# Gathered rows as 512 B strips, turned by 32x32 blocks on VectorE instead of by identity products on TensorE

## The diff under test

From slot 4 on, a gathered row comes as four strips of 512 B: partition 32*j + t receives strip j of the rows of tokens 4*t to 4*t + 3, by four indirect DMAs. Two loads from the table replace one (four record sets to each of 128 partitions, and the records themselves in the new token order), and a small addition on POOL forms the strip numbers. One DVE transpose by 32x32 blocks writes the turned tile xt in SBUF, from which ACT and DVE make xh and xl. The host permutes the columns of w_out and the rows of the gate weights to match. Slots 0 to 3 keep the gather of whole rows and the identity products, which now read with a stride of four elements. The first stage also writes a fourth word into each record.

```diff
+STRIPED = 4
...
+        strips_in = [sb(f"strip_rec{i}", [P, 4 * REC], i32) for i in range(4)]
+        strip_row = [sb(f"strip_row{i}", [P, 4], i32) for i in range(2)]
+        strip_no = sb("strip_no", [P, 1], i32)
+        id_x4 = sb("id_x4", [P, UN], i32)
+        xt = sb("xt", [P, DM], f32)
+
+        def striped(n):
+
+            return not (isinstance(n, int) and n < STRIPED)
+
+        def rounds(c, u, ring):
+
+            return (c - 1) * (4 // ring) + u // ring + 1
...
             def gathered(x):
 
-                transposed(S_ps, [x[:, kk * P:(kk + 1) * P] for kk in range(KD)], ident[:, :]).then_inc(tx_tp, 1)
+                blocks_x = x.rearrange("p (d k) -> p k d", k=KD)
+                transposed(S_ps, [blocks_x[:, kk, :] for kk in range(KD)], ident[:, :]).then_inc(tx_tp, 1)
...
-                if has(1) and not first_late:
+                if has(1) and not first_late and not striped(s + 1):
                     next_rows()
...
             def rows(s):
 
-                act.wait_ge(tx_tp, s + 1)
-                copy(xh[:, :, :], quad(S_ps), tx_hi)
+                if striped(s):
+                    act.wait_ge(m1, s)
+                    act.wait_ge(xt_d, s - STRIPED + 1)
+                    copy(xh[:, :, :], quad(xt), tx_hi)
+                else:
+                    act.wait_ge(tx_tp, s + 1)
+                    copy(xh[:, :, :], quad(S_ps), tx_hi)
...
+                dve.tensor_copy(rec[:, :, 3], id_x4[:, :])
...
-                less(xl[:, :, :], quad(S_ps), xh[:, :, :], tx_lo)
+                if striped(s):
+                    less(xl[:, :, :], quad(xt), xh[:, :, :], tx_lo)
+                else:
+                    less(xl[:, :, :], quad(S_ps), xh[:, :, :], tx_lo)
+
+            def turn_strips(c, u):
+
+                n = c * 4 + u
+                dve.wait_ge(strips_got[u % 2], rounds(c, u, 2) * 64)
+                dve.wait_ge(tx_hi, n)
+                dve.wait_ge(tx_lo, n)
+                dve.transpose(xt[:, :].rearrange("p (k g t) -> p g k t", k=KD, g=4),
+                              xg[u % 2].rearrange("p (g f k) -> p g k f", g=4, k=KD)).then_inc(xt_d, 1)
...
                     hidden(s - 1)
+                    if has(1) and striped(s + 1):
+                        turn_strips(c, u + 1)
                     relu(s)
...
                 base = pool.value_load(i_base[0:1, bass.ds(c * 4 + u - TABLED, 1)], min_val=0, max_val=TROWS - P)
-                pool.dma_start(slot_rec[u % 4][:, :], table[bass.ds(base, P), :]).then_inc(rec_in[u % 4], 16)
+                rows = table[bass.ds(base, P), :]
+                if striped(c * 4 + u):
+                    if not (isinstance(c, int) and c <= 1) or isinstance(c, int) and c == 1 and u >= 4:
+                        wait_alone(pool, row_set, c * 4 + u - 4 - STRIPED + 1, passed)
+                    four = rows.rearrange("(t g) r -> t (g r)", g=4)
+                    pool.dma_start(strips_in[u % 4][:, :], four.unsqueeze(0).to_broadcast([4, P // 4, 4 * REC])).then_inc(strip_rec_in[u % 4], 16)
+                    pool.dma_start(slot_rec[u % 4][:, :], rows.rearrange("(t g) r -> g t r", g=4)).then_inc(rec_in[u % 4], 16)
+                else:
+                    pool.dma_start(slot_rec[u % 4][:, :], rows).then_inc(rec_in[u % 4], 16)
+
+            def gather_strips(c, u):
+
+                n, b = c * 4 + u, u % 2
+                wait_alone(pool, strip_rec_in[u % 4], rounds(c, u, 4) * 16, passed)
+                if not (isinstance(n, int) and n < STRIPED + 2):
+                    wait_alone(pool, strips_got[b], (rounds(c, u, 2) - 1) * 64, passed)
+                    wait_alone(pool, xt_d, n - 2 - STRIPED + 1, passed)
+                else:
+                    wait_alone(pool, tx_tp, n - 1, passed)
+                four = strips_in[u % 4][:, :].rearrange("p (g r) -> p g r", g=4)
+                pool.tensor_tensor(strip_row[b][:, :], four[:, :, 3], strip_no[:, :].to_broadcast([P, 4]), ALU.add).then_inc(row_set, 1)
+                wait_alone(pool, row_set, n - STRIPED + 1, passed)
+                strips = x2d.rearrange("r (j e) -> (r j) e", j=4)
+                for g in range(4):
+                    pool.indirect_dma_start(xg[b][:, g * P:(g + 1) * P], None, strips,
+                                            bass.IndirectOffsetOnAxis(ap=strip_row[b][:, g:g + 1].bitcast(u32), axis=0)).then_inc(strips_got[b], 16)
 
             def gather(c, u):
 
+                if striped(c * 4 + u):
+                    gather_strips(c, u)
+                    return
                 wait_alone(pool, rec_in[u % 4], uses(c, u, 4) * 16, passed)
...
+    gates = gates.reshape(KD, P, 2 * NE).transpose(1, 0, 2)
+    laid["moe_w_out"] = inputs["moe_w_out"].reshape(FF, KD, P).transpose(0, 2, 1).reshape(FF, DM)
```

More of the change, by code:

```diff
@@ L238, in build @@
         xg_in = [sem(f"xg_in{i}") for i in range(2)]
+        strips_got = [sem(f"strips_got{i}") for i in range(2)]
+        strip_rec_in = [sem(f"strip_rec_in{i}") for i in range(4)]
+        row_set, xt_d = sems("row_set xt_d")
         tx_tp, tx_hi, tx_lo, m1, h0_ev, h1_ev = sems("tx_tp tx_hi tx_lo m1 h0_ev h1_ev")
@@ L1205, in places @@
                 dve.tensor_copy(rec[:, :, 1], id_out[:, :])
+                dve.tensor_copy(rec[:, :, 3], id_x4[:, :])
                 link(dve.reciprocal(rec[:, :, 2].bitcast(f32), r_dd[:, :]))
                 dve.tensor_scalar(id_x2[:, :], id_x2[:, :], float(UN * P), None, ALU.add)
+                dve.tensor_scalar(id_x4[:, :], id_x4[:, :], float(4 * UN * P), None, ALU.add)
                 dve.tensor_scalar(id_out[:, :], id_out[:, :], float(CH), None, ALU.add).then_inc(rt_rec, 1)
@@ L1213, in _ @@
             dve.wait_ge(consts, 3)
+            for j in range(4):
+                dve.memset(strip_no[j * 32:(j + 1) * 32, :], j)
             for e in range(NE):
@@ L1384, in _ @@
             pool.memset(pad[:, :, 0:1], 0)
-            pool.memset(pad[:, :, 1:REC], TOK).then_inc(padset, 1)
+            pool.memset(pad[:, :, 1:REC - 1], TOK)
+            pool.memset(pad[:, :, REC - 1:REC], 0).then_inc(padset, 1)
             pool.memset(rec[:, :, :], 0)
@@ L1394, in _ @@
             pool.iota(id_x2[:, :], [[P, UN]], base=1, channel_multiplier=1)
+            pool.iota(id_x4[:, :], [[4 * P, UN]], base=4, channel_multiplier=4)
             pool.iota(id_out[:, :], [[2 * S, UN]], base=0, channel_multiplier=1)
@@ L1519, in slot @@
                     load_rec(c, u + 3)
+            pool.wait_ge(consts, 4)
             pool.wait_ge(bases_set, 1)
```

## What the kernel has to compute

```python
def reference(**kwargs):                       # 4608 tokens, d_model 512
    attn_out = _attn_ref(q, k, v)              # softmax attention in chunks of 64
    x = attn_out.transpose(0, 2, 1, 3).reshape(B * S, H * D)
    x = _moe_ref(x, w_in, w_out, g_ln)         # dense layer, 512 -> 1024 -> 512
    # _moe2_ref: 8 experts, one for each token
    e_idx = np.argmax(x @ w_gate, axis=1)
    for e in range(E):
        mask = e_idx == e
        h = np.maximum(x[mask] @ w1[e], 0.0)
        ye = h @ w2[e]
        out[mask] = gate_w[mask, None] * eom[mask, e, None] * ye
```

## Baseline

| what | value |
|---|---|
| time, median of 3 runs (us) | 1029.69 (1028.4 to 1031.38) |
| span of the profiled execution (us) | 1027.2 |
| PE busy | 1010.6 us (98%) |
| DVE busy | 551.4 us (54%) |
| ACT busy | 396.3 us (39%) |
| POOL busy | 250.7 us (24%) |
| chain that ended last, share on PE | 94% |
| queue q0 (software, POOL's DMAs) | 9248 packets, 20.70 MB, 6.3% of 16 engines |
| queue q1 (hardware, SyncE's and ACT's DMAs) | 32000 packets, 75.28 MB, 22.1% |

### One profiled run, no edit

One profiled execution on the slowest core, in us unless ns is written; L12 is line 12 of the kernel. 1 busy time (PEld: TensorE's weight loads), 2 busy tenths in 40 slices (PEclk: granted clock), 3 DMA queues, 4 the chain that ended last, 5 costly groups with the idle time before them and its releaser, 6 DMA issues.

```text
span 1027.2 us, 24297 instructions
## 1 busy us (share of the span) xinstructions
PE 1010.6 (98%) x7343; PEld 839.0 (82%) x7344; DVE 551.4 (54%) x1143; ACT 396.3 (39%) x732; POOL 250.7 (24%) x457
## 2 busy tenths in 40 slices
PE   7999999999999999999999999999999999999997
PEld 5888888888888888888878888888888888888885
DVE  6886767677676767676547444233333432442521
ACT  6544443444443444434333334243343322432421
POOL 5681312112121212021323222212222222222211
PEclk9999999999999999999999999999999999999999
DMA  9352222222111222210014445233232431331110
GB/s 323 133 186 84 84 81 76 83 83 83 54 60 63 83 83 83 73 63 31 23 52 155 154 141 164 82 114 123 74 121 94 128 116 41 106 119 60 40 35 31
DMA packets 41602, 97.17 MB, mean 95 GB/s; under 512 B 8254, under 2 KB 8382, under 8 KB 41536
## 3 DMA queue, kind: packets, MB, share of 16 engines
q1 hardware_dynamic: 32000, 75.28, 22.1%
q0 software_dynamic: 9248, 20.70, 6.3%
q10 hardware_dynamic: 288, 0.27, 0.1%
HBM read 76.66 MB, written 20.60 MB: 95 GB/s over the span
## 4 chain that ended last, share of the span: by engine, by line
PE 94%; DMA 2%; issue 1%; DVE 1%; ACT 1%; SPq 0%; POOL 0%; POOLq 0%; ACTq 0%; DVEq 0%
PE H_ps L479 39%; PE Y_ps L479 39%; PE X L471 8%; PE S L471 3%; PE X L626 2%; PE S L610 2%; PE L_ps L597 1%; DMA stage<-in_moe_w_in 1%; PE L_ps L479 1%; DMA stage<-in_experts 0%; DMA xg<-x_rows,slot_rec 0%; POOL route_table L1463 0%; DMA route_table<-rec,posi 0%; DVE wx L1017 0%; ACT wx L803 0%
## 5 line engine op out<-in xcount | busy, mean ns | idle before, releaser
L479 PE MATMUL Y_ps<-wx,dh 128*128 128x512 f32 (+1 forms) x1184 | 375.9, 398 | 0.4 <-DVE dl L1017 0.4
L479 PE MATMUL H_ps<-wx,xh 128*128 (+1 forms) x960 | 262.8, 395 | 0.4 <-DVE xl L1017 0.2
L479 PEld LDWEIGHTS Y_ps<-wx,dh 128*128 128x128 f32 x1184 | 214.2, 188 | 41.1 <-DVE dl L1017 1.1
L479 PE MATMUL Y_ps<-wx,dl 128*128 128x512 f32 (+1 forms) x592 | 231.6, 391 | 0.0
L479 PEld LDWEIGHTS H_ps<-wx,xh 128*128 128x128 f32 x960 | 175.6, 188 | 34.6 <-issue 0.8
L479 PE MATMUL H_ps<-wx,xl 128*128 (+1 forms) x480 | 148.0, 390 | 0.0
L1017 DVE TENSOR_TENSOR dl<-X,dh 128x512 fp32r<-128x512 f32 x152 | 97.7, 684 | 90.4 <-ACT dh L785 89.9
L1017 DVE TENSOR_TENSOR wx<-stage,wx (+1 forms) x58 | 70.4, 1225 | 119.3 <-ACT wx L983 119.3
L479 PEld LDWEIGHTS Y_ps<-wx,dl 128*128 128x128 f32 x592 | 111.1, 188 | 24.6
L479 PEld LDWEIGHTS H_ps<-wx,xl 128*128 128x128 f32 x480 | 90.1, 188 | 19.1
L785 ACT ACTIVATE dh<-X 128x512 fp32r<-128x512 f32 x152 | 81.9, 592 | 10.5 <-PE X L471 6.1
(11 more groups left out here) (215 smaller groups left out, 1141.7 us busy)
## 6 DMA issues: line engine op xcount, KB each, us to landing
stage<-in_experts SPq DMA_DIRECT2D x64, 512.0 KB, 3.5
stage<-in_q SPq DMA_DIRECT2D x36, 256.0 KB, 3.8
stage<-in_v SPq DMA_DIRECT2D x36, 256.0 KB, 3.4
x_rows<-x SPq DMA_DIRECT2D x36, 256.0 KB, 2.5
stage<-in_k SPq DMA_DIRECT2D x35, 256.0 KB, 4.6
stage<-in_moe_w_out SPq DMA_DIRECT2D x4, 512.0 KB, 6.7
stage<-in_moe_w_in SPq DMA_DIRECT2D x3, 512.0 KB, 7.0
slot_rec<-route_table POOLq DMA_DIRECT2D x40, 2.0 KB, 2.5
```

The lines of the kernel that those rows point to most:

```text
L479: i = pe.matmul(acc[:, c0:c0 + HALF], x[:, kk, :], w(part, kk * cols + c0), start=first and x is hi and part == 0, stop=last and x is lo)
```

## On the chip

Slower: a run takes 7.2% more time than it did.

The changed kernel takes 1102.85 us (median of four runs, 1102.04 to 1104.03) against 1029.32 us: a ratio of 1.0717, 95% interval 1.0701 to 1.0733, or 73.5 us more. The prediction was 1083 us, between 1048 and 1112.

A forecast was written before the change was run, and what follows sets the result against it. The prediction took GpSimd's serial chain, about 13.9 us a slot, to become the bound over TensorE's 11.7: 1029.7 + 61 - 5 = 1086 us, lowered to 1083 us for landings that may shorten, between 1048 and 1112.

The forecast's parts named there:

- the 19.8 us forecast: TensorE in 36 slots: dropping four identity products, 0.55 us a slot, would give back 19.8 us if nothing else takes over.
- GpSimd takes over: Slots: GpSimd's serial order needs about 13.9 us, over TensorE's 11.7 and the old 12.24, and becomes the bound.
- 9.3 us of means: GpSimd's slot before the change: scatter 1.04, wait 3.72, load 0.58, wait 2.85, gather 1.09, together 9.3 us.
- 3.8 us for three gathers: GpSimd's slot: three more indirect DMAs at 1.27 us each, priced by the 128 indices and not by bytes.
- 0.5 us for the addition: GpSimd's slot: the addition and its wait, some 0.5 us, an estimate.
- 0.3 us of spacing: GpSimd's slot: 0.3 us between gather and scatter.
- the prediction's own sum: Whole kernel: 1029.7 + 61 (36 slots at 1.7 us more) - 5 = 1086 us.
- The 5 us of head start: Whole kernel: the buffers give some 5 us of head start, taken off the 61 us of loss.
- The last step down: Whole kernel: from the 1086 us sum to 1083 us, for landings that may shorten.
- The other side: GpSimd's slots: short strips issue quickly enough for its slack, TensorE stays the bound, 1010 us; faster was given 0.08.
- 2.9 us of slack: GpSimd's slot before the change: its 2.9 us of waiting for the result of the slot.
- The VectorE transpose was left without a price: VectorE: the block transpose lands on an engine about half idle, so no time was added for it.

The follow-up runs named there:

- the repaired versions: Changed kernel with the slot's own records loaded one slot later: 1012.51 us; with the strips' records also loaded ahead of the scatter: 1014.7 us.

## Review

### Why the prediction was right

**The main cause.** The kernel went from 1029.3 to 1102.9 us because GpSimd, which gathers, scatters and loads the slot records in one serial order, needs 14.45 us a slot with four strip gathers, more than TensorE, which had bounded the slots at 12.24 us. Shown both ways: three more gathers a slot, put into the kernel before without anything else of the change, took 1080.4 us; the changed kernel with one or two of its four gathers left took 1013.0 and 1012.5 us, with three 1055.6 us. In the trace of the changed kernel at least 99.7% of the chain of work that ended last is not TensorE's from 600 to 1050 us, where in the slots of the kernel before (600 to 990 us) it was TensorE's alone.

**TensorE gets lighter, which is worth 14 to 17 us and not the 19.8 us forecast.** The prediction took 0.55 us a slot, from the start of the identity products' weight loads to the start of the next product's. In the version in which the strips' records are loaded before the scatter and the slot's own records a slot later (1014.7 us), TensorE bounds the slots again, and VectorE's half of the ReLU starts at

```profile
604.32 0.69 DVE L1272 TENSOR_SCALAR cen<-H_ps 128x512 f32<-128x512 f32 x1 [0.48 <-PE H_ps L496]
...
910.79 0.69 DVE L1272 TENSOR_SCALAR cen<-H_ps 128x512 f32<-128x512 f32 x1 [0.66 <-PE H_ps L496]
```

and between these two lie 26 slots: 11.79 us each, so the four identity products were worth 0.45 us of the 12.24. The missing 0.1 us is in the rows: behind the identity products the first two weight loads of the next product took 0.35 us (812.01 to 812.36), and without them 0.45 us (804.29 to 804.74). 36 x 0.45 = 16 us, and the two versions in which TensorE bounds the slots with all four gathers gained 14.6 and 16.8 us.

**GpSimd takes over.** This was the step that carried the forecast, and it held. The prediction put the chain at 13.9 us, as 9.3 us of means, 3.8 us for three gathers, 0.5 us for the addition and 0.3 us of spacing; the trace of the changed kernel has 14.45 us. The price of a gather by its indices and not its bytes was right: a strip gather takes 1.04 us with 0.30 us before it, and the fourth of four gathers added 47 us, 1.3 us a slot. The missing 0.55 us is a sum of larger errors that partly cancel:

- The addition with the wait for its own result takes 0.40 + 0.86 = 1.26 us, where the estimate had 0.5.
- The records that the gathers need are there 1.9 us after their request, where the kernel before had 2.85 us between the load and the gather. This hides the error before it, and that is luck.
- The wait for the landing of the scatter rose from 3.7 to 4.1 us. It was 3.3 us with two gathers, 4.1 us with three and 3.4 us with one record load between gathers and scatter, so its size was not to be had from one mean, and its cause is open.
- The load of the strips' records takes 0.77 us of GpSimd in place of 0.58, and the four gathers together 0.2 us more than the sum had.

With 14.45 us in place of 13.9 the prediction's own sum gives 1029.7 + 36 x 2.2 - 5 = 1104 us. The 5 us of head start were an estimate, which no run tested alone. The last step down, from the sum's 1086 to 1083 us for landings that may shorten, went the wrong way: they grew.

**The other side, that short strips issue quickly enough to fit the slack, did not happen.** 512 B or 2 KB, an indirect DMA of 128 indices occupies GpSimd for about 1 us, so three more did not fit into 2.9 us of slack. The 1010 us of that forecast came out nearly, at 1012.5 us, but only with two of the four gathers left out, or with the wait for a scatter moved as told below.

**The VectorE transpose was left without a price, rightly.** Put alone into the kernel before, 1.08 us a slot, it left the time at 1028.3 us. TensorE's waits in the changed kernel name VectorE (31 us for the ReLU, 21 us for the low part of the tile); with the transpose moved behind the ReLU they became 54 us for the low part and the time stayed at 1102.6 us. VectorE was waiting for strips that came late. The Trainium skill, page "VectorE: DVE Perf Modes", section "The three transpose paths", says that this transpose works in 32x32 blocks only and writes to SBUF. The change is built on that, its four gathers lay the blocks in place; the trace shows one instruction of 1.09 us from a 128x512 tile to a tile in SBUF, and no run here tries more than blocks.

**What the forecast left out is that the loss could be had back.** GpSimd waits 4.1 us a slot for the scatter it has just issued, only because the next records go into the buffer that this scatter still reads. Loading a slot's own records one slot later makes that wait one for an older scatter: with this alone, all four gathers kept, the kernel took 1012.5 us, 0.9852 of the kernel before (0.9832 to 0.9872). With only the strips' records loaded before the scatter it took 1044.7 us, with both 1014.7 us. The Trainium skill, page "DMA: Bandwidth & Descriptors", section "Anatomy of one DMA — SWDGE (gpsimd) path", gives a small DMA a fixed time of about 2.0 us and puts most of it down to the write receipt, heaviest for a target in HBM. The trace agrees with the size: a record load into SBUF lands after 2.1 us at the median. That HBM is the slower target it does not show: in the kernel before, a scatter of 256 KB to HBM landed after 3.1 us and a gather of 256 KB into SBUF after 3.3 to 3.4 us. In the changed kernel the scatter took 3.7 us, and no run separates the receipt from the transfer.

### What to carry to other kernels

Before moving work off the bounding engine, sum one period of every engine that works in program order, with its waits for landings, and compare it with the period of the bound: GpSimd was busy 24% of the span before and still had only 2.9 us a slot to spare. Price an indirect DMA by the instruction, about 1.3 us for 128 indices here whatever the row's length, and look first for a wait on a transfer just issued, which a deeper or later use of the buffer removes. A wait of TensorE names the last messenger; move that messenger's work, and if only the name of the wait changes, the cause is further up.

### What the runs showed of the hardware

- An indirect DMA of 128 indices occupied GpSimd for about 1 us whatever the bytes of an index: at the median 0.96 us for 16 B, 0.96 to 0.98 us for 512 B and 1.00 to 1.03 us for 2 KB, with 0.30 us before the next. Single ones took up to 2.0 us; why is not shown.
- In the changed kernel a record load of 2 KB and one of 8 KB both landed after 2.1 us at the median.
- A wait for the landing of a scatter of 256 KB just issued cost GpSimd 3.3 to 4.1 us a slot, by the version of the kernel, and waiting for the one a slot older cost nothing (1102.9 us became 1012.5 us).
- With TensorE idle 11 to 13% of the time the granted clock read 0.95 to 0.97 in the slots of the changed kernel from 600 to 1000 us, so it was mostly at the upper of its two levels, 2.4 GHz; it read 1.00 before and in the repaired versions. The mean of a product of the first layer went from 395 to 409 ns. As at least 99.7% of the chain in the slots is not TensorE's, this did not set the time.
